# Attention, routed experts and a feed-forward layer on one core: scatters split around accumulating DMAs, x stored in pairs of heads

**Profiler page.** One profiled execution on the slowest core, in us unless ns is written; L12 is line 12 of the kernel. 1 busy time (PEld: TensorE's weight loads), 2 busy tenths in 40 slices (PEclk: granted clock), 3 DMA queues, 4 the chain that ended last, 5 costly groups with the idle time before them and its releaser, 6 DMA issues.

```text
span 1967.4 us, 35514 instructions
## 1 busy us (share of the span) xinstructions
PE 1890.4 (96%) x13072; PEld 1723.1 (88%) x13073; DVE 998.7 (51%) x1920; ACT 819.7 (42%) x1720; POOL 514.7 (26%) x510
## 2 busy tenths in 40 slices
PE   5988899999999999999999969999999999999999
PEld 5887888898999999999989859999999999999998
DVE  3877753313213131322313157677666777777665
ACT  4876723423223232322323245444444444444444
POOL 3154352211221111221112122222222222222222
PEclk9998999999999999999999989999999999999999
DMA  9877624322213131321314130000011000000000
GB/s 218 179 165 162 155 71 146 124 70 94 87 49 132 43 128 43 114 71 50 128 43 144 48 107 33 32 32 32 32 35 61 32 32 32 32 32 32 32 32 22
DMA packets 109080, 152.75 MB, mean 78 GB/s; under 512 B 51936, under 2 KB 76640, under 8 KB 106208
## 3 DMA queue, kind: packets, MB, share of 16 engines
q1 hardware_dynamic: 83648, 99.06, 16.3%
q0 software_dynamic: 25376, 52.97, 10.1%
HBM read 111.59 MB, written 40.40 MB: 77 GB/s over the span
## 4 chain that ended last, share of the span: by engine, by line
PE 84%; DMA 6%; DVE 4%; issue 3%; ACT 2%; POOL 1%; SPq 0%; POOLq 0%; DVEq 0%; ACTq 0%
PE banks L790 13%; PE banks L789 13%; PE banks L788 13%; PE banks L779 13%; PE banks L780 13%; PE banks L781 13%; PE banks L769 3%; DMA slot_row<-row_w,slot_w 2%; DMA slot_flat<-slot_i 1%; PE banks L656 1%; POOL slot_row L519 1%; DMA v_raw<-in_v 1%; DMA slot_w<-slot_flat 1%; DMA k_raw<-in_k 1%; PE banks L677 1%
## 5 line engine op out<-in xcount | busy, mean ns | idle before, releaser
L779 PE MATMUL banks<-x_hi,w_hi 128*128 128x256 f32 x2304 | 639.5, 278 | 7.5 <-DVE x_lo L1338 6.3
L781 PE MATMUL banks<-x_hi,w_lo 128*128 128x256 f32 x2304 | 638.9, 277 | 0.0
L780 PE MATMUL banks<-x_lo,w_hi 128*128 128x256 f32 x2304 | 638.8, 277 | 0.0
L788 PE MATMUL banks<-w_hi,h_hi 128*128 128x512 f32 x1184 | 467.2, 395 | 3.0 <-DVE h_lo L1420 3.0
L790 PE MATMUL banks<-w_hi,h_lo 128*128 128x512 f32 x1184 | 465.9, 393 | 0.0
L789 PE MATMUL banks<-w_lo,h_hi 128*128 128x512 f32 x1184 | 463.2, 391 | 0.0
L779 PEld LDWEIGHTS banks<-x_hi,w_hi 128*128 128x128 f32 x2304 | 434.9, 189 | 10.5 <-DVE x_lo L1338 7.2
L780 PEld LDWEIGHTS banks<-x_lo,w_hi 128*128 128x128 f32 x2304 | 434.9, 189 | 2.4
L781 PEld LDWEIGHTS banks<-x_hi,w_lo 128*128 128x128 f32 x2304 | 434.9, 189 | 0.0
L619 POOL TENSOR_SCALAR large<-u_sq 128x512 uint8<-128x512 f32 x144 | 222.4, 1544 | 585.3 <-ACT u_sq L1094 317.7
L1345 DVE SCALAR_TENSOR_TENSOR h_lo<-banks,h_hi 128x512 fp32r<-128x512 f32 x144 | 99.5, 691 | 364.9 <-ACT h_hi L1023 352.9
(11 more groups left out here) (157 smaller groups left out, 2049.0 us busy)
## 6 DMA issues: line engine op xcount, KB each, us to landing
w_raw<-in_moe_w SPq DMA_DIRECT2D x32, 1024.0 KB, 5.0
y<-y_rows SPq DMA_DIRECT2D x18, 1024.0 KB, 5.0
q_sb<-in_q SPq DMA_DIRECT2D x32, 288.0 KB, 4.5
x_rows<-x_sb SPq DMA_DIRECT2D x64, 144.0 KB, 4.0
out_x<-y_sb SPq DMA_DIRECT2D x36, 256.0 KB, 2.1
k_raw<-in_k SPq DMA_DIRECT2D x16, 288.0 KB, 5.3
v_raw<-in_v SPq DMA_DIRECT2D x16, 288.0 KB, 4.8
k_raw<-in_k POOLq DMA_DIRECT2D x16, 288.0 KB, 6.4
```

The source lines that it names most:

```text
L779: pe.matmul(part, hi, x_hi[:, c, :], start=(c == 0), stop=False)
L780: pe.matmul(part, hi, x_lo[:, c, :], start=False, stop=False)
L781: mm = pe.matmul(part, lo, x_hi[:, c, :], start=False, stop=(c == NC - 1))
L788: pe.matmul(p_y[m][:, :], hi, w_hi[par][:, o:o + DM], start=(j == 0), stop=False)
```

**Old kernel.**

| | before |
|---|---|
| median of 3 runs | 1969.92 us (1964.94 to 1972.14) |
| profiled execution, its own time | 1969.08 us |
| its span | 1967.4 us |
| PE busy | 1890.4 us (96%) |
| DVE busy | 998.7 us (51%) |
| ACT busy | 819.7 us (42%) |
| POOL busy | 514.7 us (26%) |
| DMA packets | 109080, of them 51936 under 512 B |
| stores of x (x_rows<-x_sb) | 64 DMAs of 144.0 KB |

**Reference program.**

```python
# q, k, v: (8, 8, 576, 64); pooling of 8 keys
k_p = k.reshape(B, H, Sp, 8, D).mean(axis=3)       # v_p likewise, Sp = 72
attn = softmax(q @ k_p^T / sqrt(D)); o = attn @ v_p
x = o.transpose(0, 2, 1, 3).reshape(4608, 512)
# experts: 8, two of them for each token
noisy = x @ w_gate + log1p(exp(x @ w_noise)) * noise
top2, top2_w = two largest of noisy, softmax of the two
x = sum over the two: top2_w * (relu(x @ w1[e]) @ w2[e])   # w1[e]: 512 x 1024
# feed-forward layer, width 2048
h = x @ w_in
return (h - tanh(h)) @ w_out
```

**Change tried.** Four edits. GpSimd issues a step's scatters in two lots: the first five behind the second part's accumulating DMAs, the other four a step later, between the two parts' DMAs. All scatters of steps 5 to 7 stand behind the first blocks' gathers, as 27 scatters did before. The gate's columns are laid so that x of two heads lies side by side in `x_sb`, and both are stored with one DMA of 512-byte pieces instead of two of 256-byte pieces. VectorE's shift of the first blocks' row numbers comes after head 5 of the last step instead of head 4.

```diff
-        x_sb = sb("x_sb", [TP, TT, H, XW], c=a_ctx)
+        x_sb = sb("x_sb", [TP, TT, PAIRS, 2 * XW], c=a_ctx)
...
-        wg = sb("wg", [D, H, XW], c=a_ctx)
+        wg = sb("wg", [D, PAIRS, 2, XW], c=a_ctx)
...
             def store_x(b, p):
                 sp.wait_ge(normed, b * H + (2 * p + 2))
-                for u in (2 * p, 2 * p + 1):
-                    sp.dma_start(x_v[:, bass.ds(b, 1), :, u * D:(u + 1) * D].rearrange("p o t d -> p (o t) d"),
-                                 x_sb[:, :, u, 0:D]).then_inc(x_out[p], 16)
+                sp.dma_start(x_v[:, bass.ds(b, 1), :, 2 * p * D:(2 * p + 2) * D].rearrange("p o t d -> p (o t) d"),
+                             x_sb[:, :, p, GW:GW + 2 * D]).then_inc(x_out[p], 16)
...
-            def scatter(b):
-
-                pool.wait_ge(slot_in[b % 2], 16 * (b // 2 + 1))
-                for n in range(WAY):
+            def scatter(b, begin, end):
+
+                if begin == 0:
+                    pool.wait_ge(slot_in[b % 2], 16 * (b // 2 + 1))
+                for n in range(begin, end):
...
-            def body(b, back=True):
-                if not is_last(b):
-                    for part in range(2):
-                        add_keys(b + 1, part)
-                        add_values(b + 1, part)
-                if back:
-                    scatter(b - 2)
-
-            body(0, back=False)
-            body(1, back=False)
-            for b in range(2, B - 1):
-                body(b)
+            SOME = 5
+
+            for b in range(B - 1):
+                add_keys(b + 1, 0)
+                add_values(b + 1, 0)
+                if b >= 3:
+                    scatter(b - 3, SOME, WAY)
+                add_keys(b + 1, 1)
+                add_values(b + 1, 1)
+                if b >= 2:
+                    scatter(b - 2, 0, SOME)
+            scatter(B - 4, SOME, WAY)
...
-            body(B - 1)
...
-            scatter(B - 2)
-            scatter(B - 1)
+            for b in range(B - 3, B):
+                scatter(b, 0, WAY)
             send(0, rows_a, 0)
...
-                dve.tensor_tensor(x_sb[:, :, u, :], o4[:, :, 0:XW], rden[u % 2][:, :].unsqueeze(2).to_broadcast([TP, TT, XW]), ALU.mult
+                dve.tensor_tensor(x_sb[:, :, u // 2, (u % 2) * XW:(u % 2 + 1) * XW], o4[:, :, 0:XW], rden[u % 2][:, :].unsqueeze(2).to_broadcast([TP, TT, XW]), ALU.mult
...
-                part = x_sb[:, :, :, D:XW]
-                for n in (4, 2):
-                    step(0, b, dve.tensor_tensor(part[:, :, 0:n, :], part[:, :, 0:n, :], part[:, :, n:2 * n, :], ALU.add))
+                part, other = x_sb[:, :, :, 0:GW], x_sb[:, :, :, 2 * XW - GW:2 * XW]
+                step(0, b, dve.tensor_tensor(part, part, other, ALU.add))
+                step(0, b, dve.tensor_tensor(part[:, :, 0:2, :], part[:, :, 0:2, :], part[:, :, 2:4, :], ALU.add))
...
-                    if last and s == 4:
+                    if last and s == 5:
                         dve.wait_ge(rows_a_in, 16)
```

More of the change, by code:

```diff
@@ L345, in _ @@
             for i, w in enumerate((w_gate, w_noise)):
-                sp.dma_start(wg[:, :, D + i * E:D + (i + 1) * E], w.rearrange("(h d) e -> d h e", d=D)).then_inc(loads0, 16)
+                for r, o in enumerate((i * E, D + i * E)):
+                    sp.dma_start(wg[:, :, r, o:o + E], w.rearrange("(p r d) e -> r d p e", r=2, d=D)[r]).then_inc(loads0, 16)
             sp.dma_start(noise_sb[:, :, :], noise.rearrange("(b p t) e -> p b (t e)", b=B, t=TT)).then_inc(loads0, 16)
@@ L548, in _ @@
             for p in range(PAIRS):
-                pool.wait_ge(x_out[p], 32 * (B - 3))
+                pool.wait_ge(x_out[p], 16 * (B - 3))
             for g, to in enumerate((xg, xg_b)):
@@ L573, in _ @@
             for p in range(PAIRS):
-                pool.wait_ge(x_out[p], 32 * B)
+                pool.wait_ge(x_out[p], 16 * B)
             pool.wait_ge(counted, 1)
@@ L693, in gate @@
                 if is_first(b):
-                    pe.wait_ge(loads0, 3 * 16)
+                    pe.wait_ge(loads0, 5 * 16)
                 for a in range(PAIRS):
                     mm = pe.matmul(p_x[0:KEYS, a * XW:(a + 1) * XW], vT[:, a * KEYS:(a + 1) * KEYS],
-                                   wg[:, part * PAIRS + a, :], start=True, stop=True)
+                                   wg[:, (part * PAIRS + a) // 2, a % 2, :], start=True, stop=True)
                 mm.then_inc(vg_done, 1)
@@ L1135, in _ @@
             dve.tensor_copy(tri[:, :], tri_f[:, :]).then_inc(dve_consts, 1)
-            dve.tensor_copy(wg[:, :, 0:D], ident[0:D, 0:D].unsqueeze(1).to_broadcast([D, H, D])).then_inc(dve_consts, 1)
+            unit = ident[0:D, 0:D].unsqueeze(1).to_broadcast([D, PAIRS, D])
+            dve.tensor_copy(wg[:, :, 0, GW:XW], unit)
+            dve.tensor_copy(wg[:, :, 1, 0:D], unit).then_inc(dve_consts, 1)
             dve.tensor_copy(route["iota_e"][:, :, :], iota_i[:, :, :])
@@ L1173, in normalise @@
                 dve.wait_ge(denned, b * H + (u + 1))
-                wait(dve, x_out[u // 2], b * 32)
-                dve.tensor_tensor(x_sb[:, :, u, :], o4[:, :, 0:XW], rden[u % 2][:, :].unsqueeze(2).to_broadcast([TP, TT, XW]), ALU.mult
+                wait(dve, x_out[u // 2], b * 16)
+                dve.tensor_tensor(x_sb[:, :, u // 2, (u % 2) * XW:(u % 2 + 1) * XW], o4[:, :, 0:XW], rden[u % 2][:, :].unsqueeze(2).to_broadcast([TP, TT, XW]), ALU.mult
                                   ).then_inc(normed, 1)
@@ L1218, in part2 @@
                 if is_first(b):
-                    dve.wait_ge(loads0, 3 * 16)
+                    dve.wait_ge(loads0, 5 * 16)
                 for c, by, to in ((LOG1P[2], yy, acc), (LOG1P[1], yy, acc), (LOG1P[0], y, t4)):
```

**Outcome.** Change in run time: -0.69%.

| | before | after |
|---|---|---|
| median | 1971.03 us (4 runs) | 1956.55 us (4 runs, 1954.58 to 1958.23) |
| span of the profiled execution | 1967.4 us | 1956.5 us |

The ratio is 0.9931, 95% interval 0.9916 to 0.9946, that is 14.5 us less by the medians and 11 to 17 us by the interval.

What follows compares the result with a forecast made beforehand. Up to about 250 us TensorE was held to be paced by the next step's pooled keys and values, these by GpSimd's queue. Stalls of 15.4 us, less 3, plus 3, summed to 15 us: 1955 us, range 1945 to 1966.

Steps and rivals of the forecast that it cites:

- The main cause: GpSimd's queue in the attention: five scatters instead of nine ahead of the first part's accumulating DMAs, out about 9.3 us earlier.
- the two stalls: TensorE around two accumulating DMAs on the chain: missing instructions worth 6.4 and 9.0 us, both covered, 15.4 us.
- what stays: Part of TensorE's stalls remains, since five scatters still wait for their slots: 3 us taken off the gain.
- The second part's DMAs: In GpSimd's queue the other four scatters run before these accumulating DMAs, which are needed only a step later.
- The later shift of the row numbers: Row numbers' read gets one head more before VectorE waits (2.03 us on the chain); 3 us together with the stores of x.
- the stores of x: Half as many pieces where DMA engines are 0.74 to 0.95 busy; 3 us together with the later shift.
- The way to slower: Scatters moved back delay first blocks' row numbers 9.3 us, VectorE waits, nothing won earlier: 1979 us; chance of slower 0.05.
- The expert blocks only shift: Behind the attention: blocks only shift, since last scatters and first gathers hang on its end; no size given.

Runs made afterwards that it cites:

- run 142: Not a run label: the words count instructions, 142 that TensorE ran in one 20 us stretch of the kernel before, at clock 0.83; whole kernel 1971.03 us.

**Why the prediction was right.**

The prediction was 1955 us, 15 us less than before; measured were 1956.55 us, 14.5 us less.

**The main cause, as predicted: the next step's accumulating DMAs no longer stand behind nine scatters in GpSimd's queue.** These DMAs bring the second half of the next step's keys and values; the scatters write row numbers and have more time. With the new order of that queue alone the kernel took 1960.83 us against 1970.09, and the whole change with the old order put back took 1966.46 us against 1956.99 with the new one: 9.3 and 9.5 us. The keys' DMA goes out 10.8 us behind a step's first scatter instead of 18.5 us. VectorE's waits for keys fell from 11.7 to 1.4 us, and TensorE, which had run 142 and 115 instructions in two stretches of 20 us at a clock of 0.83 and 0.74, ran 197 and 201 at 1.00. That it is the time the scatters take ahead of these DMAs, and not their mere place, is shown by the kernel before with four scatters in flight instead of two: nine scatters took 11.4 us, the old order stayed, and the time fell by 11.8 us to 1957.62. Part of that is VectorE's wait for the row numbers, 4.5 us before, which went too; the waits for keys fell to 3.5 us.

**The size of that term was too large.** The prediction put the two stalls at 15.4 us, let DMAs that go out 9.3 us sooner cover both, and took off 3 us for what stays: 12.4 us. Measured were 9.4. Three things differ. The keys' DMA went out 7.7 us sooner behind the first scatter, not 9.3, and VectorE's waits for values stayed as they were (5.2 and 5.0 us). The second part's DMAs were held to be needed a step later; in the trace after, VectorE used the second part's keys 13.7 us behind the first part's, half a step. Seven scatters ahead of the first part's DMAs took the same time as five (1957.42 and 1956.99 us), but none ahead lost 6 us, since then the second part's DMAs wait for nine. And the split has a price that the sum lacked: the scatters right behind the accumulating DMAs took 5.90 to 8.46 us to land, and GpSimd's waits for landings grew from 44.6 to 56.2 us. How much of the missing 3 us each of these makes stays open. With both remedies, new order and four in flight, another 8.6 us went (1948.36 us), and only with both did TensorE run about 420 instructions in every 40 us (before: 355 to 365).

**The later shift of the row numbers was too small in the sum, and the stores of x too large.** In the prediction the two together had 3 us. The shift one head later is worth 4.1 to 5.6 us beside the new order (1961.06 to 1956.99 us across two groups of runs, and 1960.83 to 1955.18 us within one), because it takes away most of VectorE's wait for the read of the row numbers: 5.8 us with the new order alone, 4.3 with x in pairs beside it, 0.7 with the whole change. The 4.5 us stood in the kernel before as a wait of VectorE; the prediction read only the DMA's 2.03 us on the chain, which is its last piece. The stores in 512-byte pieces gave nothing that can be told from zero: 2.2 us alone, with an interval from 5 us faster to no change, and none where they were added to the new order. The two errors nearly cancel, 3 us too much for the order and about 2 too little for the rest. That the sum of 15 us came within 0.5 us is luck; its terms were 2 to 3 us off.

**The way to slower did not come, though the wait that it named grew.** I had named that four scatters moved a step back delay the row numbers by 9.3 us, with VectorE and everything behind it waiting. Without the later shift the wait was longer with the new order (5.8 and 4.3 us in two kernels) than with the old one (4.5 and 1.7 us). But the row numbers themselves were not later: with the new order alone they were read at 229.7 us, before at 233.3 us. That the steps before ended sooner, and with them the slots came sooner, would explain it; no run shows it alone.

**The expert blocks only shift, as predicted.** Their first transposes came 9.4 us sooner, the third block's 10.8 us, and the profiled span was 10.9 us shorter. The remaining 3.6 us to the 14.5 us of the medians lie in which executions were profiled: the one before took 1969.08 us, 1.9 us less than its kernel's median, and the one after 1958.23 us, 1.7 us more. The one after also started slower (290 instructions in 60 us against 327), but such starts, between 290 and 327, came with old and new gate loads alike, and what decides them stays open.

**What to carry to other kernels.**

An engine that only issues DMAs can set the pace of the busiest one: read its timeline, find the transfer that has a deadline, and count what stands ahead of it in the same program and at what rate that goes. There are two remedies, moving the work without a deadline behind the transfer, or letting more of it be in flight; try the second first, since here four semaphores instead of two were worth 11.8 us, the reordering alone 9.3 us, the whole change 13.6 us, and the semaphores with the whole change 22 us. When work is moved back, look for whoever reads its result, because that wait can grow, and move the reader too.

**What the runs showed of the hardware.**

Larger packets made the stores of x cheaper for the DMA engines, but not by half. By the packet records of the two traces 36864 packets of 256 bytes took 19.6 ns each, 722.5 us of one engine together, and 18432 of 512 bytes took 32.7 ns each, 602.2 us together. That is 13 and 16 bytes per ns, where the same queue's packets of 2048 bytes moved 22. Spread over 16 engines the saving is 7.5 us of a span of 1957 us, and the time of the kernel with this edit alone did not move beyond its interval (ratio 0.9988, 0.9975 to 1.0002). The Trainium skill (DMA: Bandwidth & Descriptors, Specifications) gives 512 B as the least transfer for full rate, with a read-modify-write below it. The traces show no step there: the 512-byte packets gained a fifth in rate over those of 256 and were still over a quarter slower than those of 2048.

A scatter of 128 numbers of 4 bytes costs GpSimd 0.97 us and 0.30 us to the next. How late it lands seems to depend on what was issued just ahead; no run tests this alone. The eight scatters right behind a pair of accumulating DMAs in the trace after took 5.90 to 8.46 us; the ten on the chain of waits of the trace before, none of them right behind such DMAs, took 2.29 to 7.39 us, seven of them under 4. With two in flight the landing sets the rate, 2.3 us each over nine scatters in the trace before; with four and the old order nine went out 1.3 us apart (99.99 to 110.36), the rate at which GpSimd issues them.

A stall of TensorE costs more than its length. The stretches with stalls had a granted clock of 0.74 and 0.83, so part of the instructions after a stall ran at the lower of the two clocks: in the trace before, twelve matmuls took 2.18 us at 182.69, right behind a wait of 7.6 us, and twelve of the same shape 1.17 us at 187.75.
